# An mLSTM cell and two feed-forward layers on one core: the first exponents of all heads in one group of products, the first step's x taken in parts, and layer one's h split from the value's bank

### What does this kernel compute?

```python
# attention: B=2, H=8, S=768, D=40; per head, for t in range(S):
m_new  = maximum(f_gate[t] + m, i_gate[t])
f_stab = exp(f_gate[t] + m - m_new)
i_stab = exp(i_gate[t] - m_new);  m = m_new
C = f_stab * C + i_stab * outer(v[t], k[t])
n = f_stab * n + i_stab * k[t]
y[t] = sigmoid(o_gate[t]) * (C @ q[t]) / maximum(abs(n @ q[t]), 1)
# x: the heads side by side, 1536 tokens x 320
# layer one: 320 -> 1536 -> 320
xn = x / sqrt(mean(x * x) + 1e-6) * rms_g
g  = xn @ w_gate
x1 = (g * sigmoid(g) * (xn @ w_val)) @ w_out
# layer two: 320 -> 2048 -> 320
h = x1 @ w_in
y = maximum(0.01 * h, h) @ w_out2
```

### Which lines change?

The first tokens' gates lie in SBUF four times, at partitions 0, 32, 64 and 96, instead of twice. `first_exponents` runs over pairs of heads and gives four heads at once (two tiles, two halves); ScalarE's first exponential waits for all of them, and both tiles' scores come behind. The first gate product waits for the 256 full rows of x_hi, then for those of x_lo, then for the odd rows, each with a semaphore of its own; the second tile's odd rows are turned into the value's bank. Layer one's `hid` is written back into the value's bank, and both parts of h are read from there; the next value product waits until h_lo is made. One subtraction of the later gates goes from VectorE to GpSimd, two memsets go from GpSimd to VectorE, the later tables are made after the first two tiles are finished, and in the steps beside which a tile is turned the weights' copy comes behind h_hi. Layer one's h_lo is made before x_lo, except in a step beside which another tile's state is updated.

```diff
 NG = B * H
-FIRST_ROWS = HP + NG
+QUARTER = P // 4
+FIRST_ROWS = 3 * QUARTER + NG
...
             return yt[:, n % 2, :], xn[:, n % 2, :]
+        def odd_ps(n):
+            return value_ps[0:ODD, 0:P] if n == 1 else turned_ps(n)[0:ODD, 2 * P:3 * P]
...
         def _(pool):
-            for i in range(2):
-                nc.gpsimd.memset(att_sb[:, i, Q0:V0], 0.0).then_inc(cleared, 1)
             steps = [0]
...
             weigh_keys(0)
+            rest = slice(P, S)
+            pool.wait_ge(a_done, 3)
+            nc.gpsimd.tensor_tensor(ig[0:NG, rest], ig[0:NG, rest], stab[0:NG, rest], ALU.subtract).then_inc(a_done, 1)
             weigh_keys(1)
...
                     act.wait_ge(tab_done, 1)
-                    act.wait_ge(args_done, n + 1)
+                    act.wait_ge(args_done, PAIRS)
                 else:
...
                 for k in range(2):
-                    nc.scalar.activation(x_hi[:, k, tok], turned_ps(n)[:, k * P:(k + 1) * P], ACT.Copy,
-                                         scale=rms_sb[:, k:k + 1])
-                nc.scalar.activation(x_odd[0:ODD, tok], turned_ps(n)[0:ODD, 2 * P:3 * P], ACT.Copy,
+                    ins = nc.scalar.activation(x_hi[:, k, tok], turned_ps(n)[:, k * P:(k + 1) * P], ACT.Copy,
+                                               scale=rms_sb[:, k:k + 1])
+                if n < FIRST:
+                    ins.then_inc(xhi_part, 1)
+                nc.scalar.activation(x_odd[0:ODD, tok], odd_ps(n), ACT.Copy,
                                      scale=rms_sb[0:ODD, 2:3]).then_inc(xhi_done, 1)
...
                 r, cols = slot(s)
-                nc.scalar.activation(h_hi[:, r, cols], hid[:, r, 0:width(s)], ACT.Copy).then_inc(hi_done, 1)
+                nc.scalar.activation(h_hi[:, r, cols], value_ps[:, 0:width(s)], ACT.Copy).then_inc(hi_done, 1)
...
                     first2(s, s % RING)
-                if EARLY_W + s - 1 < NF1:
+                if EARLY_W + s - 1 < NF1 and not work["T"]:
                     hi_weights(EARLY_W + s - 1)
...
                 high1(s) if s < STEPS1 else high2(s, s % RING)
+                if EARLY_W + s - 1 < NF1 and work["T"]:
+                    hi_weights(EARLY_W + s - 1)
                 for n in work["O"]:
...
             dve.sem_inc(hid_done, RING)
+            for i in range(2):
+                nc.vector.memset(att_sb[:, i, Q0:V0], 0.0).then_inc(cleared, 1)
             then(nc.vector.memset(restart, 1.0))
...
                 nc.vector.tensor_copy(a_tab[:, NG:], later_a_ps).then_inc(tab_done, 1)
-                nc.vector.tensor_tensor(ig[0:NG, rest], ig[0:NG, rest], m, ALU.subtract).then_inc(a_done, 1)
-            def later_biases():
                 dve.wait_ge(tab_ps, 3)
...
                 for k in range(2):
-                    nc.vector.tensor_scalar(x_hi[:, k, 0:P], turned_ps(0)[:, k * P:(k + 1) * P], rms_sb[:, k:k + 1],
-                                            None, ALU.mult)
-                nc.vector.tensor_scalar(x_odd[0:ODD, 0:P], turned_ps(0)[0:ODD, 2 * P:3 * P], rms_sb[0:ODD, 2:3],
+                    ins = nc.vector.tensor_scalar(x_hi[:, k, 0:P], turned_ps(0)[:, k * P:(k + 1) * P],
+                                                  rms_sb[:, k:k + 1], None, ALU.mult)
+                ins.then_inc(xhi_part, 1)
+                nc.vector.tensor_scalar(x_odd[0:ODD, 0:P], odd_ps(0), rms_sb[0:ODD, 2:3],
                                         None, ALU.mult).then_inc(first_xhi, 1)
-            def x_low(n):
-                if n:
+            def x_low_main(n):
+                if n == 1:
+                    dve.wait_ge(xhi_part, FIRST)
+                elif n:
                     dve.wait_ge(xhi_done, n)
...
                 for k in range(2):
-                    nc.vector.scalar_tensor_tensor(
+                    ins = nc.vector.scalar_tensor_tensor(
                         out=x_lo[:, k, tok], in0=turned_ps(n)[:, k * P:(k + 1) * P],
...
                         op0=ALU.mult, op1=ALU.subtract)
+                if n < FIRST:
+                    ins.then_inc(xlo_part, 1)
+            def x_low_odd(n):
+                if n:
+                    dve.wait_ge(xhi_done, n)
+                tok = slice(n * P, (n + 1) * P)
                 nc.vector.scalar_tensor_tensor(
-                    out=x_odd[ODD:P, tok], in0=turned_ps(n)[0:ODD, 2 * P:3 * P],
+                    out=x_odd[ODD:P, tok], in0=odd_ps(n),
                     scalar=rms_sb[0:ODD, 2:3], in1=x_odd[0:ODD, tok].bitcast(F32),
                     op0=ALU.mult, op1=ALU.subtract).then_inc(x_done, 1)
+            def x_low(n):
+                x_low_main(n)
+                x_low_odd(n)
...
                 dve.wait_ge(in_done, 2 * s + 2)
-                nc.vector.scalar_tensor_tensor(out=hid[:, s % 2, 0:n], in0=act_buf[:, s % 2, 0:n], scalar=0.5,
+                nc.vector.scalar_tensor_tensor(out=value_ps[:, 0:n], in0=act_buf[:, s % 2, 0:n], scalar=0.5,
                                                in1=value_ps[:, 0:n], op0=ALU.mult, op1=ALU.mult)\
...
                 r, cols = slot(s)
-                nc.vector.tensor_tensor(h_lo[:, r, cols], hid[:, r, 0:width(s)],
+                nc.vector.tensor_tensor(h_lo[:, r, cols], value_ps[:, 0:width(s)],
                                         h_hi[:, r, cols].bitcast(F32), ALU.subtract).then_inc(h_done, 1)
...
                     scores(n, z)
-            later_tables()
             for n in range(FIRST):
...
                 finish(n)
-            later_biases()
+            later_tables()
             first_x_high()
-            x_low(0)
-            x_low(1)
+            for n in range(FIRST):
+                x_low_main(n)
+            for n in range(FIRST):
+                x_low_odd(n)
             first_state(0)
...
                     update_state(n)
+                if s == STEPS1:
+                    low2(s, s % RING)
+                else:
+                    x_first = beside(s)["R"]
+                    if not x_first:
+                        low1(s)
                 for n in work["T"]:
                     x_low(n)
-                low1(s) if s < STEPS1 else low2(s, s % RING)
+                if s < STEPS1 and x_first:
+                    low1(s)
                 if s - 2 in LAST1:
...
-            def first_exponents(n):
-                for q in range(PAIRS):
+            def first_exponents(q):
+                for n in range(FIRST):
                     for z in range(2):
                         r = n * H + 2 * q + z
-                        rows = slice(z * HP, z * HP + NG)
+                        r0 = (2 * n + z) * QUARTER
+                        rows = slice(r0, r0 + NG)
                         last = nc.tensor.matmul(args_ps(n, z)[:, q * P:(q + 1) * P],
-                                                ident_sb[rows, z * HP + r:z * HP + r + 1].broadcast_to([NG, P]),
+                                                ident_sb[rows, r0 + r:r0 + r + 1].broadcast_to([NG, P]),
                                                 acum[rows, 0:P], start=False, stop=q == PAIRS - 1)
...
                 pe.wait_ge(xn_done, n + 1)
+                if n == 0:
+                    pe.wait_ge(tab_done, 2)
                 _, x = att_out(n)
...
                     nc.tensor.transpose(turned_ps(n)[:, k * P:(k + 1) * P], x[:, k * P:(k + 1) * P], ident_sb)
-                nc.tensor.transpose(turned_ps(n)[0:ODD, 2 * P:3 * P], x[:, 2 * P:DM], ident_sb).then_inc(t_done, 1)
+                nc.tensor.transpose(odd_ps(n), x[:, 2 * P:DM], ident_sb).then_inc(t_done, 1)
...
                 for j, (lhs, rhs) in enumerate(xs):
-                    if tiles and j == 4:
+                    if tiles and j == 0:
+                        pe.wait_ge(xhi_part, tiles)
+                    elif tiles and j == 4:
+                        pe.wait_ge(xlo_part, tiles)
+                    elif tiles and j == 6:
                         pe.wait_ge(x_done, tiles)
...
             def value(s):
-                pe.wait_ge(hid_done, after(s - 1))
+                if s > 0:
+                    pe.wait_ge(h_done, s)
                 in_product(value_ps, w1_sb[:, STEPS[s][2], :], KT * P, LO1, cols1(s), width(s))\
...
                     pe.wait_ge(gate_used, s)
+                elif s == STEPS1 + 1:
+                    pe.wait_ge(h_done, STEPS1)
                 pe.wait_ge(hid_done, after(s - 2))
...
             pe.wait_ge(a_done, 1)
-            first_exponents(0)
-            pe.wait_ge(a_done, 2)
-            table(first_c_ps, ig, 0, 1)
+            for q in range(PAIRS):
+                if q == PAIRS // 2:
+                    pe.wait_ge(a_done, 2)
+                    table(first_c_ps, ig, 0, 1)
+                first_exponents(q)
             scores(0)
-            first_exponents(1)
...
             scores(1)
-            pe.wait_ge(a_done, 3)
-            pe.wait_ge(decay_done, 3)
-            table(later_a_ps, acum, 1, SEQ_TILES)
             within(0)
             within(1)
```

(11 more changed lines are left out.)

### What did one profiled run look like?

How to read it: one execution, slowest core, us unless ns; L and a number is a source line. 1 busy time by engine, 2 the same in 40 slices (tenths; PEclk the granted TensorE clock), 3 DMA queues, 4 the chain that set the end, 5 groups by cost and what they waited for, 6 DMA issues and landing times.

```text
span 444.3 us, 8226 instructions
## 1 busy us (share of the span) xinstructions
PE 433.1 (97%) x3237; PEld 378.3 (85%) x3237; DVE 234.1 (53%) x434; ACT 195.3 (44%) x431; POOL 93.6 (21%) x99
## 2 busy tenths in 40 slices
PE   6989999999999999999999999999999999999997
PEld 5888889999788888887888888998999999999996
DVE  7577777666557645555533335354333333533544
ACT  3677674555354525234333226544343343333332
POOL 3587953221112111001333103440000000000000
PEclk9999999999999999999999999999999999999999
DMA  6687642323303130000322101300000000010101
GB/s 205 240 280 238 193 167 72 100 94 106 121 1 124 46 130 0 1 1 0 97 66 65 32 2 32 104 28 1 0 1 0 1 1 1 22 39 0 61 0 59
DMA packets 10628, 30.38 MB, mean 68 GB/s; under 512 B 1296, under 2 KB 3200, under 8 KB 10592
## 3 DMA queue, kind: packets, MB, share of 16 engines
q1 hardware_dynamic: 10592, 29.88, 21.0%
HBM read 27.87 MB, written 2.01 MB: 67 GB/s over the span
## 4 chain that ended last, share of the span: by engine, by line
PE 83%; POOL 5%; issue 5%; ACT 3%; DVE 2%; DMA 1%; SPq 1%; POOLq 0%; DVEq 0%; ACTq 0%
PE gate_ps L1082 23%; PE value_ps L1082 23%; PE out_ps L1119 9%; PE out_ps L1155 9%; PE turn_ps L1155 6%; POOL w_sb L463 3%; PE out_ps L1123 3%; PE c_ps L1155 3%; PE turn_ps L1018 2%; PE turn_ps L1057 2%; PE turn_ps L1035 1%; DMA att_sb<-in_qk 1%; POOL w_sb L465 1%; ACT w_sb L586 1%; PE c_ps L1047 1%
## 5 line engine op out<-in xcount | busy, mean ns | idle before, releaser
L1082 PE MATMUL gate_ps<-x_hi,w_sb 128*128 128x512 f32 (+1 forms) x280 | 68.7, 367 | 2.8 <-DVE act_buf L850 1.5
L1082 PE MATMUL value_ps<-x_hi,w_sb 128*128 128x512 f32 (+1 forms) x280 | 68.7, 367 | 0.0
L1082 PEld LDWEIGHTS gate_ps<-x_hi,w_sb 128*128 128x128 f32 x280 | 47.2, 190 | 11.6 <-issue 1.5
L1082 PEld LDWEIGHTS value_ps<-x_hi,w_sb 128*128 128x128 f32 x280 | 47.5, 190 | 7.3 <-DVE hid L856 0.6
L875 DVE TENSOR_TENSOR h_lo<-hid,h_hi 128x512 fp32r<-128x512 f32 x48 | 33.2, 693 | 33.7 <-ACT h_hi L611 33.7
L606 ACT ACTIVATE h_hi<-hid 128x512 fp32r<-128x512 f32 (+1 forms) x46 | 24.6, 535 | 59.1 <-DVE hid L856 59.0
L850 DVE SCALAR_TENSOR_TENSOR act_buf<-act_buf,gate_ps 128x512 f32<-128x512 f32 (+1 forms) x46 | 26.0, 566 | 43.9 <-ACT act_buf L592 43.8
L1119 PE MATMUL out_ps<-h_hi,w_sb 128*128 128x512 f32 (+1 forms) x184 | 48.2, 348 | 0.0
L870 DVE TENSOR_TENSOR h_lo<-hid,h_hi 128x512 fp32r<-128x512 f32 (+1 forms) x46 | 36.3, 790 | 21.4 <-ACT h_hi L606 21.1
L611 ACT ACTIVATE h_hi<-hid 128x512 fp32r<-128x512 f32 x48 | 30.4, 632 | 37.7 <-DVE hid L863 36.6
L592 ACT ACTIVATE act_buf<-gate_ps 128x512 f32<-128x512 f32 (+1 forms) x46 | 23.0, 500 | 48.9 <-PE gate_ps L1082 48.8
(11 more groups left out here) (147 smaller groups left out, 797.0 us busy)
## 6 DMA issues: line engine op xcount, KB each, us to landing
raw<-in_w SPq DMA_DIRECT2D x12, 544.0 KB, 4.8
att_sb<-in_tok SPq DMA_DIRECT2D x12, 484.0 KB, 5.1
raw<-in_w SPq DMA_DIRECT2D x16, 352.0 KB, 3.0
expo<-decay_scratch SPq DMA_DIRECT2D x10, 512.0 KB, 5.4
att_sb<-in_qk SPq DMA_DIRECT2D x24, 160.0 KB
out_y<-y_acc SPq DMA_DIRECT2D x12, 160.0 KB, 1.9
consts_sb<-in_consts SPq DMA_DIRECT2D x1, 129.5 KB, 2.3
y_acc<-in_first_gates SPq DMA_DIRECT2D x1, 80.0 KB, 2.4
```

What stands on the lines that cost most here:

```text
L1082: last = nc.tensor.matmul(ps[:, 0:n], lhs, rhs, start=(j == 0), stop=(j == len(xs) - 1))
```

### What were the times without the change?

| | |
|---|---|
| time, median of 3 | 446.25 us (446.0 to 446.79) |
| profiled execution's own time | 446.04 us |
| its span | 444.3 us |
| granted clock of TensorE over the span | 1.00 |
| busy: TensorE, VectorE, ScalarE, GpSimd | 433.1, 234.1, 195.3, 93.6 us |
| TensorE busy in 0 to 5, 5 to 20, 20 to 25 us | 1.62, 14.96, 3.81 us |
| TensorE busy in 25 to 40, 40 to 60, 60 to 100 us | 14.44, 18.02, 39.51 us |
| eight gate products of a narrow step (in the chain) | 1.18 us |
| eight out products of a narrow step (in the chain) | 0.71 + 0.23 us |
| wide step near 150 us: from first gate product to first value product | 1.94 us |
| the same step's out products, first to last start | 1.60 us |
| hid, h_hi, h_lo of a narrow step (mean of h_lo 0.51) | 0.42, 0.40, 0.43 us |
| hid, h_hi, h_lo of a wide step, means | 0.69, 0.63, 0.77 us |

### What was predicted before the run?

Bound by one chain up to 23.0 us, then by nearly always busy TensorE. Minus 1.5, minus 0.5, minus 0.5 and plus 0.8 us sum to minus 1.7 us: 444.5 us, range 442.4 to 446.4.

### Did it help?

Change in run time: -0.39%.

The changed kernel takes 444.83 us (median of 7 runs, 444.24 to 444.98) against 446.48 us (7 runs, 446.0 to 446.79): 1.65 us less, a ratio of 0.9961 with a 95% interval of 0.9951 to 0.9971. The profiled execution took 444.87 us with a span of 443.1 us. The one shown of before took 446.04 us, 0.44 us under its median, so the two traces differ by only 1.2 us.

What follows compares the result with a forecast made beforehand.

Steps and rivals of the forecast that it cites:

- the prologue's exponents: Prologue: four row quarters run together, all heads end near 7.2 us, ScalarE goes through without its gap; minus 1.5 us.
- The weights' copies on ScalarE and the subtractions on GpSimd: Behind the prologue: they follow the same chain and move forward with it; no size of its own given.
- x in parts: First gate product: starts about 0.35 us earlier, saves about 0.6 us of waiting for x_lo and x_odd; minus 0.5 us.
- The h split: Layer one's h read from PSUM: minus 0.5 us for relieved subtractions, plus 0.8 us for value products waiting on h_lo.
- The relief: VectorE's h subtraction no longer has both inputs in SBUF beside GpSimd's; some waits return in weight-paced steps; minus 0.5 us.
- The waits for h_lo: Value products wait for h_lo instead of hid; a few narrow steps stall by 0.3 to 0.5 us; plus 0.8 us.
- The clock: Whole kernel: the clock is granted in full throughout; no size given.
- the other side: Most of twenty narrow steps' value products wait 0.2 us, weights' pace swallows prologue's gain; 447.6 us; slower at 0.11.

### Why was the prediction right in sum, and where it was wrong?

The forecast was 444.5 us, faster, by 1.7 us; measured were 444.83 us and 1.65 us. That the sum came out so close was luck: one term had nearly the right size, one was given back, a gain and its cost were both put too small, and a loss of 1.1 us was not foreseen.

**The main cause is the prologue's exponents, and that step was right.** It was said that four row quarters run together, that ScalarE then takes all exponentials without its gap of 1.5 us, and that this is worth 1.5 us. With the exponents alone put back into two groups the kernel took 446.38 us, 1.6 to 1.9 us more than the changed one (444.83 and, measured again, 444.49 us) and level with the kernel before (ratio 0.9997, 0.9987 to 1.0007). Its first gate product started 1.43 us later and its last ones 1.7 us later. The weights' copies on ScalarE and the subtractions on GpSimd hang on the same chain and moved with it, as forecast: the subtraction that started at 24.65 us in the kernel before starts at 23.16 us. All other edits together, with the exponents put back, changed the time by nothing that can be measured; the small moves among them (two memsets, one subtraction, the later tables, the weights' copies behind h) were not undone one by one.

**x in parts: 0.5 us forecast, 0.36 us at the first step, almost none behind it.** With the parts undone alone the first value product came 0.36 us later, when the prologue's own shift is taken off, but step 3 only about 0.04 us. The step that failed is that a wait saved in the first step is carried on: two steps later the value product stands still for h_lo (0.31 us in a run with x in parts), and starts only 0.08 us later with the parts undone. The median of that run, 444.90 us, is 0.41 us above 444.49 us with overlapping intervals, so the end's share stays open.

**The h split: net plus 0.3 us forecast, minus 0.6 to 1.0 us measured.** The mechanism was right and both sizes were off. The relief was put at 0.5 us from one wait of 0.57 us; it is 1.8 us between steps 3 and 11, with two of the waits named below already taken off. In the kernel before, the h_lo of step 3 took 3.06 us, since it read two SBUF operands while GpSimd made a subtraction of 2.42 us, and it ended only 0.28 us behind that; behind it the gated product was late and TensorE waited 0.71 us. The narrow h_lo took 820 ns on average before and 425 ns after; the mean of 0.51 us in the table of the kernel before holds for the steps from 60 us on, and leaves out the early ones. The Trainium skill's "GPSIMD Engine Reference", section 1, Specifications, lists GpSimd's SBUF interfaces as shared with VectorE, with contention for VectorE instructions with two SBUF inputs; the trace agrees (3.06 against 0.42 us). Here nearly all of the price fell on VectorE: GpSimd's 1024-column subtraction took 2.45 us on average before and 2.41 after, and its 64-column one 385 and 325 ns. The price stood in the longest rows of the group, not in the one instance that was read.

The waits for h_lo were put at 0.8 us. They are 0.41, 0.41 and 0.90 us at steps 5, 8 and 12, 1.7 us together, where ScalarE has exponentials or VectorE a tile's denominators before h. Two more stand at steps 1 and 2: there h_hi stands behind a weight copy (1.10 us) and four exponentials (1.27 us). The lead of the changed kernel falls from 1.69 us at the first gate product to 1.08 at step 3; with h back in SBUF alone that stretch is 0.29 us shorter, so these two waits cost about 0.3 us and the cause of the other 0.3 stays open. With h back in SBUF alone the kernel took 445.47 us, so the relief outweighs the waits. The same split alone in the kernel before gave nothing, 446.36 us against 446.13 us (ratio 1.0003, 0.9993 to 1.0013): with x_lo ahead of h_lo one more wait, of 0.64 us, stands at step 9. That the split needs the new order is likely from this, but not shown: in that trace 0.93 us was also lost ahead of step 3, against 0.61 us in the changed kernel.

**The order of h_lo and x_lo was not costed at all.** The diff shows h_lo made ahead of x_lo. In step 33 that delays the last tile's x_odd, and the gate product of step 34, the first one to read that tile, waits 1.20 us for it with TensorE full on both sides. With this one case put back the kernel took 443.54 us (ratio 0.9934, 0.9917 to 0.9950): 1.0 to 1.3 us lost in the change as it is, and 1.08 us by the traces between steps 33 and 34.

**The clock, and a theory that fell.** It was said that the clock is granted in full throughout. The profile reads 1.00, but products of 256 columns take 0.21 us up to about 26.5 us in both kernels and 0.12 us after it. The fall of the lead from 2.12 us at the first value product to 0.98 at the second was first put down to TensorE's rate, which doubles at about 26.5 us in both first traces. In another execution of the changed kernel the rate rose at 24.3 us and the value product still started at 26.73 us, after 1.00 us of waiting for h_lo. So the moment of the rate moves nothing there in the changed kernel. What it does to the kernel before, whose second value product waits for no h_lo, was not measured; both first traces have the slower rate up to about 26.5 us, so it does not make the difference between them.

Nor did the other side come: the value products did not wait in most narrow steps, and the prologue's gain was not swallowed by the pace of the weights.

### What carries over to other kernels?

When a buffer's next writer is made to wait for a later stage of its readers, list for each step what each engine has queued ahead of that stage: here five of 45 steps had a weight copy, exponentials or another tile's work there, and those held all the waits. Look for an elementwise SBUF-to-SBUF operation of VectorE beside a long GpSimd operation by its longest rows, in the stretch where both are busy: reading one operand from a bank that is free anyway brought 3.06 us down to 0.42. An order of two pieces of work can be right in one step and wrong in another; decide it by who reads which of them first.

### What did the runs show of the hardware?

Twice as many 16-row products, four at a time in four quarters of the rows, took about as long as two at a time in two halves: the changed kernel's 32 exponent products ran from 5.35 to 7.6 us, the 16 of one tile in two halves took 2.08 us.

Beside a long subtraction of GpSimd, one of VectorE with both inputs in SBUF can last until GpSimd's is over. In the kernel before and in the one with h back in SBUF, six 256-column h_lo of 1.59 to 3.14 us ended 0.28 to 0.29 us behind a 1024-column subtraction of GpSimd, whether they had started 1.1 us behind its start or 0.4 us ahead of it. Not every overlap does this: an h_lo that started at 48.83 us, 0.74 us ahead of GpSimd's, took 1.05 us and ended inside it.

TensorE's rate is not what its busy share suggests, and the granted clock did not always show it. In the first profile of the changed kernel the granted clock reads 1.00 throughout, yet 256 columns take 0.21 us up to about 26.4 us (the level of 1.2 GHz) and 0.12 us after it (2.4 GHz). In the run in which the last tile's x_lo and x_odd came ahead of h_lo again the clock is shown. Stretches of that run, TensorE alone (us, length, busy and instructions, granted clock, DMA share, GB/s):

```profile
12.00:15.00 3.00, 2.63 (x50) 1.00 0.77 306
15.00:18.00 3.00, 2.23 (x62) 1.00 0.49 175
18.00:21.00 3.00, 1.77 (x9) 0.62 0.90 285
21.00:24.00 3.00, 3.00 (x14) 0.50 1.01 315
24.00:27.00 3.00, 2.74 (x17) 0.74 0.71 266
27.00:30.00 3.00, 2.77 (x29) 1.00 0.91 281
```

At the higher level the 32 small products of the first states took 0.81 us there and 1.32 us in the first profile:

```profile
16.41 0.81 PE L1083 MATMUL c_ps<-att_sb,kw 128*40 128x41 f32 x32
```

The clock then fell to the lower level, after TensorE had idled for up to 1.20 us at a time, and rose again in the first steps; the prologue of that run was 0.41 us shorter at the first gate product, and the edit, which acts at step 33 alone, has no part in it. The higher level is not enough for that: with h back in SBUF the 32 small products took 0.81 us too, and the first gate product started at 21.37 us. There a subtraction of GpSimd began at 14.83 us and the norm's operation behind it at 17.46 us, against 14.42 and 17.05 us in the shorter prologue. Over the profiles the last rise lay between 24.3 and 28.5 us. The Trainium skill's "TensorE: Matmul & The Clock Gate", Part 1, says that the clock gate passes all of the clock's pulses or half of them, and that the moment of the transition varies from run to run. The two levels and the moving moment agree with these traces (24.3 and 26.4 us for one and the same kernel). Two traces of a kernel can thus differ by some tenths of a microsecond in the first 30 us without any cause in the code.
